# Attention and mixture of experts in one kernel: q, k and w3 laid out transposed and v by token on the host, and another order of work within a pair of heads

**Trace summary.** One profiled execution on the slowest core, in us unless ns is written; L12 is line 12 of the kernel. 1 busy time (PEld: TensorE's weight loads), 2 busy tenths in 40 slices (PEclk: granted clock), 3 DMA queues, 4 the chain that ended last, 5 costly groups with the idle time before them and its releaser, 6 DMA issues.

```text
span 801.1 us, 15289 instructions
## 1 busy us (share of the span) xinstructions
PE 753.9 (94%) x4824; PEld 619.7 (77%) x4825; DVE 310.5 (39%) x830; ACT 213.8 (27%) x587; POOL 176.4 (22%) x196
## 2 busy tenths in 40 slices
PE   3899999799998999999999987999999999999995
PEld 2566666564547888888888867989999899998994
DVE  2577777668116454445445541121111211112111
ACT  3588878641422200000001203212212121121120
POOL 6011111115620620000002605222212222222221
PEclk9899999979999999999999998999999999999998
DMA  4344444805854330000010523010020100200001
GB/s 91 84 105 97 95 97 103 257 28 179 309 153 161 121 132 26 13 26 17 23 26 16 181 83 104 1 65 14 1 79 1 66 13 0 79 0 26 14 0 40
DMA packets 80168, 58.60 MB, mean 73 GB/s; under 512 B 65408, under 2 KB 65408, under 8 KB 80128
## 3 DMA queue, kind: packets, MB, share of 16 engines
q1 hardware_dynamic: 71872, 33.91, 15.9%
q10 hardware_dynamic: 5344, 14.68, 5.4%
q0 software_dynamic: 2912, 9.48, 3.1%
HBM read 42.55 MB, written 11.57 MB: 68 GB/s over the span
## 4 chain that ended last, share of the span: by engine, by line
PE 88%; DVE 4%; issue 4%; SPq 3%; DVEq 0%; ACT 0%; DMA 0%; POOL 0%; POOLq 0%
PE bank2and L1252 5%; PE bank4and L1105 4%; PE bank4and L1107 4%; PE bank4and L1106 4%; PE bank0and L1410 4%; PE bank0and L1412 4%; PE bank0and L1411 4%; PE bank2and L1410 4%; PE bank2and L1412 4%; PE bank2and L1411 4%; PE bank0and L1105 4%; PE bank6and L1107 4%; PE bank6and L1105 4%; PE bank0and L1107 4%; PE bank0and L1106 4%; PE bank6and L1106 4%
## 5 line engine op out<-in xcount | busy, mean ns | idle before, releaser
L490 POOL TENSOR_TENSOR wall<-stage,wall 128x2048 fp32r<-128x2048 f32 (+1 forms) x10 | 46.0, 4608 | 225.6 <-ACT wall L697 155.3
L1082 DVE TENSOR_TENSOR ab_sb<-a_sb,bank2and 128x384 f32<-128x384 f32 x48 | 26.6, 554 | 175.3 <-PE bank2and L1412 175.3
L583 ACT ACTIVATE prob<-neg_s,neg_max 128x256 f32<-128x256 f32 (+2 forms) x160 | 74.4, 469 | 26.0 <-DVE neg_max L814 26.0
L513 POOL TENSOR_TENSOR abT_lo<-ab_sb,abT_hi 128x384 fp32r<-128x384 f32 x48 | 48.6, 1014 | 143.9 <-ACT abT_hi L722 143.9
L718 ACT ACTIVATE a_sb<-bank0and 128x384 f32<-128x384 f32 x48 | 23.6, 492 | 175.2 <-PE bank0and L1412 175.2
L1410 PE MATMUL bank0and<-yT_hi,wall 128*128 128x384 f32 x192 | 65.0, 338 | 1.5 <-DVE yT_lo L1073 1.5
L1412 PE MATMUL bank0and<-yT_hi,wall 128*128 128x384 f32 x192 | 64.8, 337 | 0.0
L1411 PE MATMUL bank0and<-yT_lo,wall 128*128 128x384 f32 x192 | 64.7, 337 | 0.0
L1412 PE MATMUL bank2and<-yT_hi,wall 128*128 128x384 f32 x192 | 64.1, 334 | 0.0
L1411 PE MATMUL bank2and<-yT_lo,wall 128*128 128x384 f32 x192 | 64.1, 334 | 0.0
L1410 PE MATMUL bank2and<-yT_hi,wall 128*128 128x384 f32 x192 | 64.1, 334 | 0.0
(11 more groups left out here) (228 smaller groups left out, 1479.0 us busy)
## 6 DMA issues: line engine op xcount, KB each, us to landing
stage<-in_moe_w ACTq DMA_DIRECT2D x12, 1024.0 KB, 5.3
x_cur<-x_sorted SPq DMA_DIRECT2D x28, 256.0 KB, 2.7
q_raw<-in_q SPq DMA_DIRECT2D x32, 128.0 KB, 2.3
k_raw<-in_k SPq DMA_DIRECT2D x32, 128.0 KB, 2.3
v_sb<-in_v SPq DMA_DIRECT2D x32, 128.0 KB, 2.3
late_w<-in_moe_w SPq DMA_DIRECT2D x8, 512.0 KB, 10.2
y_cur<-y_sb SPq DMA_DIRECT2D x5, 768.0 KB, 3.6
wout_sb<-in_moe_w_out SPq DMA_DIRECT2D x2, 1024.0 KB, 7.0
```

The source lines that it names most:

```text
L490: return pool.tensor_tensor(wall[:, ds(lo_at, CH)], stage[j % 2], wall[:, ds(hi_at, CH)].bitcast(F32), ALU.subtract)
L513: pool.tensor_tensor(abT_lo[:, f, :], ab_sb[f % 2], abT_hi[:, f, :].bitcast(F32), ALU.subtract).then_inc(ab_lo_done, 1)
L583: act.activation(prob[u][0:rows, 0:nk], neg_s[u % 5][0:rows, 0:nk], ACT.Exp, scale=-1.0, bias=neg_max[0:rows, u:u + 1], accum_out=rowsum[j ...
L1082: dve.tensor_tensor(ab_sb[f % 2], a_sb[f % 2], bank[2 + f % 2][:, 0:BN], ALU.mult).then_inc(ab_ready, 1)
```

**Timings so far.**

| | before |
|---|---|
| time, median of 3 runs (lowest to highest) | 801.46 us (798.71 to 803.53) |
| the profiled execution's own time | 802.97 us |
| its span in the profile | 801.1 us |
| TensorE (PE) busy | 753.9 us, 94% |
| TensorE weight loads (PEld) busy | 619.7 us, 77% |
| VectorE (DVE) busy | 310.5 us, 39% |
| ScalarE (ACT) busy | 213.8 us, 27% |
| GpSimd (POOL) busy | 176.4 us, 22% |
| DMA packets, bytes | 80168, 58.60 MB |
| packets under 512 B | 65408 |
| chain that ended last | PE 88%, DVE 4%, issue 4%, SP's DMA queue 3% |

**Reference program.**

```python
# q, k, v: (batch 4, heads 8, seq 576, head_dim 64), float32; window 128
scores = scale * np.matmul(q, k.transpose(0, 1, 3, 2))
mask = (rel >= 0) & (rel < window)
scores = np.where(mask, scores + bias[None], -1000000000.0)
attn = np.exp(scores - np.max(scores, axis=-1, keepdims=True))
attn = attn / (np.sum(attn, axis=-1, keepdims=True) + 1e-09)
x = np.matmul(attn, v)            # then to (2304 tokens, 512)
# top 1 of 8 experts: 512 -> 1024 -> 512 for the tokens of each
e_idx = np.argmax(x @ w_gate + modality_bias[modality_id], axis=1)
out[mask] = gate_w[mask, None] * (np.maximum(x[mask] @ w1[e], 0.0) @ w2[e])
# second block, 512 -> 1024 (gated) -> 1024 -> 512
h = (out @ m_w1) * (out @ m_w2) @ m_w3
return h @ m_w_out
```

**Change tried.** Numpy lays q and k out as [pair, 128 channels of two heads, 640 tokens], padded with zeros, v as [pair, 128 tokens, tile, head, channel], and w3 in transposed blocks. The transposes of q, k and w3 on TensorE and the copies out of PSUM on ScalarE are gone, and each of q, k and v of a pair is one DMA where it was four. Within a pair, each engine's work is put in another order: the last tile of probabilities is transposed at the end of its own pair, tile 2 is copied out by VectorE and tile 3 by ScalarE, and the inverse of the sums is taken early. w_out is loaded in eight parts spread over the loop, and the w3 blocks go straight into the buffers that TensorE reads.

```diff
-    LOADS = 4 * 16
-    QK_LOADS = 8 * 16
+    LOADS = 16
+    QK_LOADS = 2 * 16
...
         def probT_landed(p, i):
-            if i == 2:
+            if i == 3:
                 return probT_by_act, p + 1
-            return probT_by_dve, p * 4 + (1, 2, 0, 3, 4)[i]
+            return probT_by_dve, p * 4 + min(i, 3) + 1
...
+            def load_pair(dst, src, p, landed):
+                sp.dma_start(dst, src[ds(p, 1), :, :].rearrange("o p c -> p (o c)")).then_inc(landed, 16)
...
             def next_qk(p, j):
-                sp.wait_ge(kT_psum, p - 1)
+                sp.wait_ge(s_psum, (p - 1) * QT)
...
             for g in range(LATE_BUFS, FC):
-                sp.wait_ge(late_T_psum, g - LATE_BUFS + 1)
+                sp.wait_ge(late_psum, g - LATE_BUFS + 1)
                 load_late(g)
...
@@ GpSimd
-                for j in range(2):
-                    pool.memset(xo[j], 0.0)
...
@@ ScalarE, pair
                 exp_tile(p, j, 0)
-                if not is_last:
-                    evac_qT(p + 1, 1 - j)
                 exp_tile(p, j, 1)
-                if not is_last:
-                    evac_kT(p + 1, 1 - j, 3)
                 exp_tile(p, j, 2)
                 if not is_first:
                     evac_oT(p - 1)
-                evac_probT(p, 2)
                 exp_tile(p, j, 3)
                 exp_tile(p, j, 4)
+                evac_probT(p, 3)
...
@@ VectorE, pair
                 biased_scores(p, j, 0, is_first)
                 if not is_first:
-                    evac_probT(p - 1, 3)
+                    inverse_sums(p - 1, 1 - j)
+                    evac_probT(p - 1, 4)
                 biased_scores(p, j, 1, is_first)
-                if not is_first:
-                    evac_probT(p - 1, 4)
+                evac_probT(p, 0)
                 biased_scores(p, j, 2, is_first)
-                evac_probT(p, 0)
                 evac_probT(p, 1)
                 biased_scores(p, j, 3, is_first)
+                evac_probT(p, 2)
                 biased_scores(p, j, 4, is_first)
                 if not is_first:
-                    attended_rows(p - 1, 1 - j)
+                    keep_logits(p - 1, 1 - j)
+                    normalise(p - 1, 1 - j)
...
@@ TensorE, pair
-                if not is_last:
-                    pe.wait_ge(qk_ld[1 - j], after * QK_LOADS)
-                    if not is_first:
-                        pe.wait_ge(normed, p)
-                    past_wait(pe)
-                    transpose_rows(q_raw[1 - j], 6, qT_psum)
                 scores(p, j, 1)
                 if not is_first:
-                    transpose_prob(p - 1, 4)
+                    prob_v(p - 1, None, 1 - j, 3)
+                transpose_prob(p, 0, is_first)
                 scores(p, j, 2)
-                if not is_last:
-                    pe.wait_ge(qT_ready, p + 2)
-                    past_wait(pe)
-                    transpose_rows(k_raw[1 - j], 6, kT_psum)
-                transpose_prob(p, 0, is_first)
                 if not is_first:
-                    prob_v(p - 1, None, 1 - j, 3)
+                    pe.wait_ge(normed, p)
+                    prob_v(p - 1, None, 1 - j, 4)
+                transpose_prob(p, 1)
                 scores(p, j, 3)
-                transpose_prob(p, 1)
-                if not is_first:
-                    if is_last:
-                        pe.wait_ge(normed, p)
-                    else:
-                        pe.wait_ge(kT_ready, p + 2)
-                    prob_v(p - 1, None, 1 - j, 4)
                 transpose_prob(p, 2)
                 scores(p, j, 4)
                 if not is_first:
                     rows_and_logits(p - 1, col)
...
+                transpose_prob(p, 3)
+                if not is_last:
+                    pe.wait_ge(qk_ld[1 - j], after * QK_LOADS)
+                    past_wait(pe)
+                    scores(p + 1, 1 - j, 0)
                 prob_v(p, this, j, 1, is_first)
-                if not is_last:
-                    pe.wait_ge(qT_ready, p + 2)
-                    pe.wait_ge(kT_ready, p + 2)
-                    scores(p + 1, 1 - j, 0)
                 prob_v(p, this, j, 2)
-                transpose_prob(p, 3)
+                transpose_prob(p, 4)
...
@@ TensorE, behind attention
-            late_transpose(0)
+            late_times_wout(0, range(0, 2))
             rows_and_logits(PAIRS - 1, HP - 1)
-            late_transpose(1)
-            late_times_wout(0, range(0, 5))
+            late_times_wout(0, range(2, 6))
             pe.wait_ge(onehot_ready, 1)
...
-            late_times_wout(0, range(5, FC))
-            late_transpose(2)
-            late_times_wout(1, range(FC))
-            for g in range(3, FC):
-                late_transpose(g)
-                late_times_wout(g - 1, range(FC))
+            late_times_wout(0, range(6, FC))
+            for g in range(1, FC - 1):
+                late_times_wout(g, range(FC))
```

More of the change, by code:

```diff
@@ L17, with attention_moe_kernel @@
 MASKED = -1.0e30
-def attention_moe_kernel(nc, q, k, v, modality, w_gate, mod_bias, w1, w2, m_w1, m_w2, m_w3, m_wout, out):
-    B, H, S, D = q.shape
+def attention_moe_kernel(nc, shape, q, k, v, modality, w_gate, mod_bias, w1, w2, m_w1, m_w2, m_w3, m_wout, out):
+    B, H, S, D = shape
     N, DM = out.shape
@@ L104, in attention_moe_kernel @@
     a = Region(R_EVEN)
-    q_raw = [a(f"q_raw{j}", [P, QT, 2, D]) for j in range(2)]
-    k_raw = [a(f"k_raw{j}", [P, QT, 2, D]) for j in range(2)]
     v_sb = [a(f"v_sb{j}", [P, QT, 2, D]) for j in range(2)]
@@ L110, in attention_moe_kernel @@
     qT = [a2(f"qT{j}", [P, QT * P]) for j in range(2)]
-    kT = [a(f"kT{j}", [P, S]) for j in range(2)]
+    kT = [a(f"kT{j}", [P, QT * P]) for j in range(2)]
     prob = [a(f"prob{j}", [P, 2 * P]) for j in range(UNITS)]
@@ L127, in attention_moe_kernel @@
     wout_sb = o("wout_sb", [P, FC, DM])
-    late_w3 = [o(f"late_w3{j}", [P, F]) for j in range(LATE_BUFS)]
-    late_w3T = [o(f"late_w3T{j}", [P, FC, P]) for j in range(2)]
+    late_w3T = [o(f"late_w3T{j}", [P, FC, P]) for j in range(LATE_BUFS)]
     late_out = [o(f"late_out{j}", [P, DM]) for j in range(2)]
@@ L185, in attention_moe_kernel @@
     assert fo.at <= R_STAGE
-    q_heads = q.rearrange("b h s d -> (b h) s d")
-    k_heads = k.rearrange("b h s d -> (b h) s d")
-    v_heads = v.rearrange("b h s d -> (b h) s d")
     w1_rows = w1.rearrange("e (c p) f -> p e c f", p=P)
@@ L195, in attention_moe_kernel @@
     wout_rows = m_wout.rearrange("(c p) d -> p c d", p=P)
-    w3_rows = m_w3.rearrange("(c p) g -> p c g", p=P)
     def unit(u):
@@ L219, in attention_moe_kernel @@
         waits_passed = sem("waits_passed")
-        qT_psum, qT_ready, pads_set, kT_psum, kT_ready = map(
-            sem, ("qT_psum", "qT_ready", "pads_set", "kT_psum", "kT_ready"))
+        pads_set = sem("pads_set")
         s_psum, neg_ready, prob_ready, probT_psum, pv_done = map(
             sem, ("s_psum", "neg_ready", "prob_ready", "probT_psum", "pv_done"))
-        probT_by_act, probT_by_dve, tails_zeroed = map(sem, ("probT_by_act", "probT_by_dve", "tails_zeroed"))
+        probT_by_act, probT_by_dve = map(sem, ("probT_by_act", "probT_by_dve"))
         oT_ready, o_rows_psum, rinv_step, normed, xo_free, lg_step, lg_ready = map(
@@ L234, in attention_moe_kernel @@
         wout_ld = sem("wout_ld")
-        late_T_psum, late_T_ready, late_psum, late_ready = map(sem, ("late_T_psum", "late_T_ready", "late_psum", "late_ready"))
+        late_psum, late_ready = map(sem, ("late_psum", "late_ready"))
         late_ld = [sem(f"late_ld{j}") for j in range(LATE_BUFS)]
@@ L283, in probT_landed @@
         def probT_landed(p, i):
-            if i == 2:
+            if i == 3:
                 return probT_by_act, p + 1
-            return probT_by_dve, p * 4 + (1, 2, 0, 3, 4)[i]
+            return probT_by_dve, p * 4 + min(i, 3) + 1
         o_tail = bank[7][:, 512 - TAIL:512]
-        def late_T_bank(g, half):
-            return bank[half if g == 0 else 6 - g % 2 * 2 + half]
         def late_bank(g):
@@ L303, in _, with load_wout @@
         def _(sp):
[L304 to L308, removed]
+            def load_pair(dst, src, p, landed):
+                sp.dma_start(dst, src[ds(p, 1), :, :].rearrange("o p c -> p (o c)")).then_inc(landed, 16)
             def load_qk(p, j):
-                for raw, src in ((q_raw[j], q_heads), (k_raw[j], k_heads)):
-                    for h in range(2):
-                        load_head(raw[:, :, h, :], src[ds(p * 2 + h, 1), :, :], qk_ld[j])
+                load_pair(qT[j], q, p, qk_ld[j])
+                load_pair(kT[j], k, p, qk_ld[j])
             def load_v(p, j):
[L316 to L321, removed]
+                load_pair(v_sb[j].rearrange("p i h d -> p (i h d)"), v, p, v_ld[j])
+            def load_wout(n):
+                sp.dma_start(wout_sb[:, ds(n, 1), :], wout_rows[:, ds(n, 1), :]).then_inc(wout_ld, 16)
             load_qk(0, 0)
@@ L337, in load_late @@
```

(92 more changed lines are left out.)

**Forecast.** The prediction took TensorE to set the pace in the attention loop, at 8.4 us a pair. It summed 13 us from the pairs, 7 at the start and 5 from w3 to 25 us, so 776 us, range 764 to 787.

**After the run.** Change in run time: -4.7%.

The changed kernel takes 763.91 us (median of 4 runs, 763.12 to 764.7) against 801.49 us before (4 runs, 798.71 to 803.53). The ratio is 0.9533, with a 95% interval of 0.9503 to 0.9564: 37.6 us faster. The span of the profiled execution is 762.2 us, from 801.1.

What follows compares the result with a forecast made beforehand.

Steps and rivals of the forecast that it cites:

- 0.6 us a pair goes for certain: Attention loop: transposes of q and k, on the chain with 0.31 and 0.30 us a pair, go, saving 0.6 us.
- The new order should save some 0.3 us a pair more: Attention loop: a product with v between TensorE's waits for VectorE's copy and the scores' maximum saves some 0.3 us a pair.
- 13 us had been forecast for 15: Attention loop: pairs fall from 9.02 to 8.1 to 8.2 us; 15 pairs times 0.9 us are 13 us.
- TensorE sets the pace: Attention loop: TensorE, busy 25.97 of 28 us, is the limit, a pair costing it 8.4 us.
- The start saves an estimated 7 us: Start: the chain waits until 26.4 us for pair 2's k; a quarter of the loads starts pair 1 7 us earlier.
- 5 of the 7.0 us of w3 transposes: Behind attention: eight groups of 0.87 us, 7.0 us, go; some returns as a wait for the routing, so 5 count.
- The way to a slower end: Attention loop: TensorE waits a further 0.70 us copy at each of five tiles, giving 833 us; chance of slower 0.03.

**Why the prediction was right in its direction and its time lay at the edge.**

The prediction was 776 us with a range of 764 to 787 us. Measured were 763.91 us against 801.49 us before, a gain of 37.6 us where 25 were forecast. The time lies 0.1 us below the low end of the range, within the spread of the runs (763.12 to 764.7 us). Direction and kind were right: start, pairs and w3 product all got shorter. The sizes were off, and one term, the end of the loop of pairs, was missing.

**The main cause of the outcome** is not one part. Up to the first product of the expert stage the change gains 39.1 us. With q, k and v of each pair brought by one load in place of four, and nothing else, the kernel before reached that product 16.9 us earlier and took 785.57 us, against 801.02 us beside it: 8.8 us at the start, 7.7 at the end of the loop, 0.4 in the loop. The new order of work within a pair is worth 12.3 us at the same mark: with the old order put back the changed kernel took 777.93 us. The stretch of the w3 product is 6.1 us shorter by the two traces. What is left, 3.8 us, is 2.7 in the loop, where the transposes of q and k and their copies went, 2.0 at the start and 0.9 lost at the loop's end. So loads and order carry 29 of 39 us, and the transposes taken off TensorE, which look like the point of the change, carry about 10 at most. The loads were measured in the kernel before and the order in the changed one; in another sequence the shares can come out otherwise, as two parts of the change each take away the same wait at the loop's end.

**"0.6 us a pair goes for certain"** is the step that failed first. The 0.31 and 0.30 us of transposes of q and k stood on the chain of waits, and the prediction took their removal as a gain of that size. With them gone and the old order kept, a pair took 8.82 us in place of 9.06: 0.24 us. In their place the chain runs over VectorE, with two copies of the transposed probabilities of 0.70 us a pair where there had been one. Around the place of q's transposes TensorE gained 0.11 us, since the transpose behind them waits for such a copy.

**"The new order should save some 0.3 us a pair more"** was sized wrong the other way: 0.79 us. A transpose of probabilities needs the copy of the one before. In the old order, once q's and k's transposes are gone, TensorE has a single piece of other work between two transposes at three places of a pair; in the new order at one, and there the one copy that is left on the chain stands (0.70 us at 79.05 us, with TensorE waiting 0.46 us). The sum of both terms, 0.9 us forecast and 1.03 measured, was near only because the two errors offset each other. Measured over 13 pairs that is 13.4 us, and 13 us had been forecast for 15.

**"TensorE sets the pace"**, read from 25.97 busy us of 28, lies behind both. In the changed kernel the same matmuls of four pairs were busy 32.42 us in the old order and 29.78 us in the new one, at the same granted clock. An engine that was 92% busy (32.42 of 35.28 us) could still take 0.79 us less for a pair, so its busy time was no floor. The Trainium skill, page "Perfetto Trace Analysis", section "Identifying the Most-Contended Engine", warns that matmul busy time is a poor measure of how near the engine is to its limit, because matmuls are pipelined; these two windows agree. VectorE was busy 76% of the loop before and 88% after.

**"The start saves an estimated 7 us"**: 11.0 us were measured. One load each for q, k and v gives 8.8 of them; the rest of the change gives 2.2. The prediction saw that many small loads hold up the start, but counted too little: TensorE's waits for k alone had been 10.9 us, and with one load each, as in the changed kernel, there is one of 4.6 us. The waits make 6.3 of the 8.8 us; what makes the rest is not shown. One thing to look at is the length of the matmuls. In the changed kernel the same score product takes 0.63 us at first and 0.38 us from 21 us on:

```profile
19.18 0.63 PE L1069 MATMUL bank0and<-kT,qT 64*128 64x256 f32 x1
...
21.36 0.38 PE L1069 MATMUL bank0and<-kT,qT 64*128 64x256 f32 x1
```

In the kernel before it still took 0.63 us at 29.4 us. The windows up to 20 us read a granted clock of 1.00 in both kernels, with the product at 0.63 us, so at the start that column does not tell these two speeds apart.

**The end of the loop was not in the sum**: 8.6 us. The chain of the kernel before has a wait of 3.84 us there, named only "issue", ahead of a product with v, and the granted clock behind it is 0.50 of full for 6.2 us. It was v of pair 14, queued behind 4 MB of w_out and w3. With these loads spread as in the changed kernel, and all else as before, the stretch from the rows of pair 13 to the rank matmul fell from 29.2 to 21.6 us. With them put ahead of v again in the changed kernel, v landed 12.2 us after its request, at 139.1 us, the product began at 139.21 us, and the kernel took 775.45 us. The Trainium skill, page "DMA: Bandwidth & Descriptors", section "Queues, rings and completion order", says that on each DMA engine the descriptors of a ring are consumed in the order of the ring; the 12.2 us here, against a median of 4.2 us for v in the changed kernel, agree. The diff showed the new places of these loads; the prediction didn't ask what they had cost. With only v of pair 14 moved ahead, 5.5 us came of the 7.7 us that spreading all of them gave (the stretch took 23.8 us) and a second hole of 1.62 us stayed; what waited there is not shown.

**"5 of the 7.0 us of w3 transposes"** was near, and for the reason given: 7.0 us of transposes went, and TensorE now waits 1.85 us for the routing ahead of the rank matmul, which they used to cover. By the marks, from the rank matmul on 6.1 us went: six groups of 0.87 us, and one of the products with w_out, 6.87 / 8 = 0.86 us, that now stands ahead of that mark. The other two groups stood ahead of it, in the stretch that the end of the loop shortened, and what they gave there was not measured by itself.

**The way to a slower end**, a further wait for one copy at each of five tiles, did not come: one copy is on the chain of a pair in the changed kernel.

That the order is worth 0.79 us a pair is measured without the transposes of q and k. The new order with these transposes kept was not run, so it stays open whether it would bring as much beside them.

**What to carry to other kernels.**

The length of a piece on the chain of waits is not yet the gain of removing it: here 0.61 us a pair gave 0.24. Before counting it, look at what stands just behind it, here a 0.70 us copy on another engine. When a diff moves loads, ask of each load on the same queue what stood ahead of it and who waited for it: a large load whose data is wanted late should not stand ahead of a small one that is wanted now, and a wait that the profile can name only "issue" ahead of a matmul is to be held against the landing of that matmul's operands. Twelve loads a pair kept SyncE at it for over 7 us of a pair (116.57 to 123.92 us in one pair of the kernel before), which delays not only these loads but every one behind them.

**What the runs showed of the hardware.**

- A hole in TensorE's work costs more than its length. Behind a hole of 3.84 us the granted clock was 0.50 of full (1.2 GHz) for 6.2 us; with hole and low clock gone the stretch was 7.7 us shorter. Behind a hole of 8.76 us it was 0.56 over 4.8 us, and the stretch 10.5 us longer. The Trainium skill, page "TensorE: Matmul & The Clock Gate", section "Part 1: The HAM clock gate", has the clock at one of two levels by how busy the array has just been; the window at 0.50 agrees, and the 0.56 is a mean over a window, so it can hold some time at the upper level.
- The issue of a load itself can take long: 4.71 us for one of the four parts of v with 4 MB ahead, where such an issue elsewhere took about 0.5 us. The 4 MB alone don't do it: behind the same 4 MB in the changed kernel, with v in one load, the issues took 0.47 and 0.37 us.
- Fewer loads with longer rows made the kernel 15.5 us faster (785.57 against 801.02 us), though the queue's share of the DMA engines hardly changed. The loads themselves did not land sooner: k took 3.8 us in one load, and its larger parts 2.3 us each in the kernel before, by the medians; at the start of the kernel before, the chain stands on SyncE's issues until the last part of k. Number and row length were not changed apart. With the whole change the packets under 512 B fell from 65408 to 7904, but the queue's share of the 16 engines' span only from 15.9% to 14.8%:

```profile
DMA packets 28804, 60.12 MB, mean 79 GB/s; under 512 B 7904, under 2 KB 7904, under 8 KB 28768
...
q1 hardware_dynamic: 20512, 35.48, 14.8%
```
